# Order of unit 0's values, passes of the first up product by 96 tokens, and one low part on VectorE

**Profiler page.** How to read it: one execution, slowest core, us unless ns; L and a number is a source line. 1 busy time by engine, 2 the same in 40 slices (tenths; PEclk the granted TensorE clock), 3 DMA queues, 4 the chain that set the end, 5 groups by cost and what they waited for, 6 DMA issues and landing times.

```text
span 627.1 us, 11294 instructions
## 1 busy us (share of the span) xinstructions
PE 614.7 (98%) x4753; PEld 572.8 (91%) x4753; DVE 282.8 (45%) x485; ACT 235.3 (38%) x442; POOL 243.6 (39%) x210
## 2 busy tenths in 40 slices
PE   4999999999999999999999999999999999999997
PEld 3799999999999999999888999888999888999886
DVE  7655653535344322746332445332445332445332
ACT  4866553333333424544420344420344421344220
POOL 5585560010013316786620286610386610384000
PEclk9999999999999999999999999999999999999999
DMA  8394300110000004010000310100310001310111
GB/s 345 138 420 165 111 34 20 33 37 1 2 0 1 1 33 169 34 68 1 33 1 11 157 68 2 35 0 21 149 68 2 33 1 27 141 34 2 51 51 50
DMA packets 9314, 40.02 MB, mean 64 GB/s; under 512 B 1184, under 2 KB 1312, under 8 KB 7712
## 3 DMA queue, kind: packets, MB, share of 16 engines
q1 hardware_dynamic: 9120, 39.19, 17.2%
q10 hardware_dynamic: 144, 0.12, 0.1%
HBM read 36.95 MB, written 2.36 MB: 63 GB/s over the span
## 4 chain that ended last, share of the span: by engine, by line
PE 95%; DVE 2%; ACT 1%; DMA 1%; issue 0%; POOL 0%; SPq 0%; ACTq 0%
PE banks L810 31%; PE banks L733 28%; PE banks L700 15%; PE banks L720 15%; PE banks L600 1%; PE banks L664 1%; PE banks L652 1%; PE banks L614 1%; DMA q_in<-q_dram 1%; PE banks L630 1%; PE banks L689 0%; PE banks L623 0%; DVE a_pool L1189 0%; DVE stat_loc L1165 0%; POOL w_lo L1470 0%
## 5 line engine op out<-in xcount | busy, mean ns | idle before, releaser
L733 PE MATMUL banks<-t_form,a_form 128*128 128x288 f32 x768 | 117.7, 295 | 0.0
L810 PE MATMUL banks<-w_hi,eg_hi 128*128 128x512 f32 x288 | 112.1, 389 | 0.0
L810 PE MATMUL banks<-w_hi,eg_lo 128*128 128x512 f32 x288 | 112.1, 389 | 0.0
L810 PE MATMUL banks<-w_lo,eg_hi 128*128 128x512 f32 x288 | 112.0, 389 | 0.0
L733 PEld LDWEIGHTS banks<-t_form,a_form 128*128 128x128 f32 x768 | 107.3, 188 | 0.0
L700 PE MATMUL banks<-x,w_hi 128*128 128x384 f32 x376 | 98.1, 342 | 0.2 <-DVE g_lo L1317 0.2
L733 PE MATMUL banks<-b_form,a_form 128*128 128x288 f32 x576 | 92.0, 295 | 0.0
L1040 ACT ACTIVATE eg_hi<-h 128x1024 fp32r<-128x1024 f32 x36 | 38.2, 1061 | 118.8 <-PE banks L810 118.8
L733 PEld LDWEIGHTS banks<-b_form,a_form 128*128 128x128 f32 x576 | 81.9, 188 | 0.2
L700 PEld LDWEIGHTS banks<-x,w_hi 128*128 128x128 f32 x376 | 67.3, 188 | 1.6 <-issue 0.9
L1315 DVE SCALAR_TENSOR_TENSOR banks<-g_full,consts,banks 128x384 f32<-128x384 f32 x48 | 29.8, 622 | 76.5 <-ACT g_full L1079 76.2
(11 more groups left out here) (115 smaller groups left out, 838.3 us busy)
## 6 DMA issues: line engine op xcount, KB each, us to landing
a_raw<-w_dram SPq DMA_DIRECT2D x16, 512.0 KB, 3.2
w_lo_full<-w_dram SPq DMA_DIRECT2D x4, 2048.0 KB, 8.2
v_buf<-vwin_dram SPq DMA_DIRECT2D x6, 512.0 KB, 8.0
w_raw<-w_in_dram SPq DMA_DIRECT2D x3, 1024.0 KB
w_raw<-w_out_dram SPq DMA_DIRECT2D x3, 1024.0 KB
q_in<-q_dram SPq DMA_DIRECT2D x6, 384.0 KB, 5.6
out_dram<-acc SPq DMA_DIRECT2D x6, 256.0 KB, 2.0
v_tok<-vtok_dram SPq DMA_DIRECT2D x1, 1280.0 KB, 8.4
```

Source lines behind the costliest of these rows:

```text
L733: mm = e.matmul(bank_of(u, which), w, m, start=start and k == 0 and j == 0, stop=k == KB // 2 - 1 and j == 2, skip_group_check=True)
L810: mm = e.matmul(bank, a[:, f, :], w[:, f, :], start=(f == 0 and j == 0), stop=(f == E_BLOCKS - 1 and j == 2))
```

**Timings so far.**

| what | us |
|---|---|
| median of three runs (629.66 to 629.99) | 629.84 |
| the profiled execution, own time | 629.27 |
| its span in the trace | 627.1 |
| TensorE busy in the span | 614.7 |
| VectorE, ScalarE, GpSimd busy | 282.8, 235.3, 243.6 |
| chain of waits: share of TensorE | 95% |

**Computes.**

```python
out_d = sm_attn(q_d, k_d, v_d)              # q, k, v averaged over 4 tokens
out_up = np.repeat(out_d, 4, axis=2)
mask = np.abs(pos[:, None] - pos[None, :]) < 4
attn = softmax(where(mask, scale * q @ k.T, -1e9))
x = (out_up + attn @ v)                     # 1152 tokens x 512
h = x @ w_in                                # 512 x 2048
r = np.maximum(h, 0.0)
x = (s * (r * r) + b) @ w_out               # 2048 x 512
p = domain_probs / (domain_probs.sum(-1, keepdims=True) + 1e-09)
for e in range(4):
    out += p[:, e:e + 1] * (np.maximum(x @ w1[e], 0.0) @ w2[e])
```

**Patch.** The diff does three things. In the order of TensorE, unit 0's values stand between the turn and the pooled turn of unit 1, and ScalarE rounds the first weight block ahead of its copy of that pooled turn. The high passes of the first up product go by one block of 96 tokens each instead of two, 32 matmuls instead of 16; the low passes stay at 192 columns. On VectorE, in the step in which a later unit is at stage 3 (of those steps only step 9, unit 3, has a low part on VectorE), the low part of a weight block comes behind the squared ReLU of that step and not ahead of the normalisation.

```diff
--- before.py
+++ after.py
@@ -681,18 +681,17 @@
                 h = banks[:, 4 + n % 2, 0:XB * blocks[1]].rearrange("p (b t) -> p b t", t=XB)
                 if n == 0:
 
-                    units = [(h[:, 2 * u:2 * u + 2, :], (2 * u, 2)) for u in range(2)]
-                    for u, (out, part) in enumerate(units):
-                        e.wait_ge(x_hi, 2 * u + 2)
+                    for b in range(blocks[1]):
+                        e.wait_ge(x_hi, b + 1)
                         for k in range(KB):
                             for j, a in enumerate((w_hi[i], w_lo[i])):
-                                e.matmul(out, a[:, fb, P * k:P * (k + 1)], x_blocks(HI, k, part), start=(u == 0 and k == 0 and j == 0),
-                                         stop=False, skip_group_check=True)
-                    for u, (out, part) in enumerate(units):
+                                e.matmul(h[:, b:b + 1, :], a[:, fb, P * k:P * (k + 1)], x_blocks(HI, k, (b, 1)),
+                                         start=(b == 0 and k == 0 and j == 0), stop=False, skip_group_check=True)
+                    for u in range(2):
                         e.wait_ge(x_lo, 2 * u + 2)
                         for k in range(KB):
-                            mm = e.matmul(out, w_hi[i][:, fb, P * k:P * (k + 1)], x_blocks(LO, k, part), start=False,
-                                          stop=(u == 1 and k == KB - 1), skip_group_check=True)
+                            mm = e.matmul(h[:, 2 * u:2 * u + 2, :], w_hi[i][:, fb, P * k:P * (k + 1)], x_blocks(LO, k, (2 * u, 2)),
+                                          start=False, stop=(u == 1 and k == KB - 1), skip_group_check=True)
                 else:
                     for k in range(KB):
                         passes = split_passes(w_hi[i], w_lo[i], x_blocks(HI, k, blocks), x_blocks(LO, k, blocks))
@@ -830,10 +829,11 @@
 
             e.wait_ge(at_copied, 1)
             turn(1)
-            pooled_turn(1)
+
             e.wait_ge(ld_v, 16)
             e.wait_ge(atp_copied, 1)
             values(0)
+            pooled_turn(1)
             pooled_values(0)
 
             e.wait_ge(at_copied, 2)
@@ -1052,8 +1052,8 @@
             copy_pooled_turned(0)
             copy_pooled_v()
             copy_turned(1)
+            split_high((0, 0))
             copy_pooled_turned(1)
-            split_high((0, 0))
             copy_up(0)
             split_high((0, 1))
             copy_up(1)
@@ -1372,8 +1372,11 @@
                 tile, f = divmod(n, F_BLOCKS)
                 if f == 1 and tile:
                     copy_tile(tile - 1)
-                for block in SPLITS[n]:
-                    if low_on_vector(n, block[0]):
+
+                behind = any(stage == 3 for _, stage in later_units(n))
+                lows = [block for block in SPLITS[n] if low_on_vector(n, block[0])]
+                if not behind:
+                    for block in lows:
                         split_low(block)
                 for unit, stage in later_units(n):
                     if stage == LAST_STAGE:
@@ -1388,6 +1391,9 @@
                         normalise(unit)
                         pooled_normalise(unit)
                 squared_relu(n, XB * MLP_TILES[tile][1])
+                if behind:
+                    for block in lows:
+                        split_low(block)
 
                 for t in range(TILES - 1):
                     if n == T_FORMS_AT[t]:
```

**After the run.** The kernel needs nearly the same time, 0.31% more.

| | before | after |
|---|---|---|
| median, us | 629.47 (13 runs) | 630.46 (13 runs, 629.88 to 634.85) |
| ratio of the runs | | 1.0031, 95% interval 1.002 to 1.0041 |
| mean of the 13 runs, us | 629.43 | 631.44 |
| executions with a mean granted clock of 0.997 or less | | 5 of 13 |
| profiled execution, its span, its mean clock | 629.27, 627.1, 1.000 | 634.12, 631.9, 0.994 |

The kernel is 0.31% slower by the ratio of the runs, some 2 us between the means; the two medians are 0.99 us (0.16%) apart. The times of after fall in two groups: seven lie between 629.88 and 630.46 (median 630.18, all at a clock of 1.000), six between 631.24 and 634.85. Five of these six have a mean granted clock of 0.994 to 0.997; the sixth (634.85) shows 1.000, and I can't explain it. I call the first group the undisturbed executions.

A forecast was written before the change was run, and what follows sets the result against it. The prediction took TensorE as nearly always at work in the changed stretch. Its terms, +0.65 - 0.3, made 629.84 about 630.1 us; it predicted 630.0 us, range 629.1 to 630.8.

The forecast's parts named there:

- 0.65 us more for the first product: First up product on TensorE: it ends at 28.1 against 27.49, 0.65 us later, with 32 high passes for 16.
- A pass of 96 columns takes the 0.11 us of one of 192, so 16 more cost 1.8 us: First up product: a load of 128 weight columns sets 0.11 us per high pass; 32 take 3.55 us.
- the rival of a cheaper pass: First up product: 96 columns paced below 0.11 us; at 0.06 it ends 0.7 early, giving 628.8; chance one in six.
- The clock stays full: First up product: not stated in the prediction, which took all 32 high passes at 0.11 us.
- The new order of the turns, unit 0's values directly behind unit 1's first turn, brings 0.4 us: Turns of unit 1: the values take the slot behind the first turn, about 0.4 us less TensorE idle time.
- The first product starts 0.8 us earlier: First up product: one x block copy is enough; with the 0.4 us it starts at about 23.7, not 24.49.
- The moved low part brings 0.3 us at unit 3: Unit 3: the up product at 75.89 no longer waits 0.25 us for g_lo; 0.3 us taken off.
- A later copy on ScalarE might push the x blocks by 0.9 us: ScalarE: unit 1's later pooled copy pushes up's copies and x blocks by 0.9 us, giving 631.1; slower chance 0.05.

**Why the prediction missed.**

The main cause of the loss is the division of the first up product's high passes into blocks of 96 tokens. It has two prices. The 32 passes in place of 16 cost 1.3 us also where the clock stays full: with the passes by pairs put back the changed kernel took 628.85 us, with them by blocks 630.2, the median of the seven executions in which nothing disturbed it. And in 5 of 13 executions the mean granted clock was 0.994 to 0.997, which goes with 1 to 4 us more in each of these. In the one of them that was profiled TensorE's clock fell from 2.4 to 1.2 GHz among the thin passes of 96 columns and was low from 27.0 to 33.8 us; where it fell in the other four no trace shows. The rest of the change gives back 0.5 us.

The 2.0 us between the means (629.43 and 631.44) divide so: 0.75 is the distance of the seven undisturbed executions (629.88 to 630.46, clock 1.000, mean 630.18) from the kernel before, 0.9 comes from the five with a low clock, and 0.36 from the one of 634.85 us with a full mean clock, which stays unexplained.

The prediction was "no change", 630.0 us, with a range of 629.1 to 630.8 on a kernel before at 629.84. Its own sum, 0.65 us more for the first product and 0.3 less at unit 3, makes 630.19 and not 630.0 or 630.1. That the median of 630.46 lies in the range is luck: the kernel before ran at 629.47 beside it, and the difference of 0.99 us on 629.84 would be 630.83. By the ratio of the runs the kernel is 0.31% slower, with an interval of 0.20 to 0.41%, and the forecast called no change what stays within 0.2%.

Point by point:

- *A pass of 96 columns takes the 0.11 us of one of 192, so 16 more cost 1.8 us.* Right at the full clock. The thin passes start 0.11 us apart in the trace, and with 192 columns streamed in each of the 32 the pace was the same 0.11 and the median 630.21. That it is the weight load that sets this pace is read from these two facts and from the loads, which start 0.11 us apart as well; no run changed the width of the weights. The Trainium skill (TensorE: Matmul & The Clock Gate, LDWEIGHTS) gives columns / 1.2 for a load in ns, by an estimate 107 ns for 128 weight columns, and the distance of the loads agrees. The same page's Back-to-back issue gap gives 81 ns for 128 columns; these float32 passes of 96 columns kept 0.11 us in steady stretches, so here the measurement decides, and the rival of a cheaper pass fell.
- *The clock stays full.* This was never said, and it is the step that failed: the sum took every pass at the pace of the full clock and put a fall of it at nothing, without a reason. Without the six executions above 631 us the difference would have been 0.7 us, 0.11%. In the profiled execution the passes behind 27 us came at 0.21 us, and the low passes took 1.79 us in place of 0.89. With the passes by blocks alone in the old kernel, five of nine executions had a mean clock of 0.995 to 0.997, and in the traced one TensorE had not stood from 19.10 us to the fall at 27.4. With 192 columns streamed in place of 96, one of twelve had a low clock, and that one at another place, behind a pause of 2 us. With thin passes for half the blocks only, none of twelve; with the passes by pairs, none of twelve.
- *The new order of the turns, unit 0's values directly behind unit 1's first turn, brings 0.4 us.* Wrong in size, and the second step that failed. From unit 1's turn to unit 1's values it is 4.91 us before (18.10 to 23.01) and 4.85 after (18.30 to 23.15). Behind the turn 0.23 us was saved, but the pooled values took 2.17 us in place of 2.00: the wait had mostly moved. With 0.06 in place of 0.4 the prediction's sum is 0.7 us more, the distance that the undisturbed executions have. The agreement is in part luck, as other terms were off too (below). A gap ahead of one instruction is not yet time on the path of those behind it.
- *The first product starts 0.8 us earlier.* It started 0.26 earlier by the time of the trace (24.23 against 24.49), 0.46 counted from the turn: 0.4 because one x block was enough, so that it stood straight behind the values as forecast, and 0.06 from the order.
- *The moved low part brings 0.3 us at unit 3.* Right in kind, and it brought a little more: from the turn to the next up product 0.65 us in place of 1.06. With the high passes by pairs put back in the changed kernel, the time from the end of the first product to the end of the span is 599.06 us (27.74 to 626.8), and 599.54 before (27.56 to 627.1).
- *A later copy on ScalarE might push the x blocks by 0.9 us.* It didn't: unit 1's pooled copy began 1.04 us later (21.08 against 20.04), but the first copy of up began at 22.16 against 22.20, and the rounding of x at 23.49 against 23.36. With the high passes by pairs that order, together with the moved low part, ran 0.5 us faster than before.

Left open: why the undisturbed executions of the old kernel with its passes by blocks are 1.4 us above before, where the distances in the trace make 1.0 by an estimate (28.6 against 27.56 for the end of the first product, at 0.111 us for each of 32 passes and 0.89 for the low ones); whether the other executions above 631 us have the pause of the profiled one, in which TensorE stood within the first product from 24.67 to 25.66, too; and the one execution of 634.85 us with a full mean clock.

**What to carry to other kernels.**

Where a pass costs the same whatever its columns, as here at 96 and 192 (0.11 us each), dividing the moving operand buys an earlier start at the price of one more full pass per piece. Count the added passes against the wait that they fill: here 1.8 us of passes for at most 0.5 us of wait. And where a change makes a stretch of TensorE thinner, look at the granted clock of several executions and not at one profile's busy share: two groups of times in one kernel are the sign, and the distance of starts shows it in the trace.

**What the runs showed of the hardware.**

- The clock can fall while TensorE's rows show it at work throughout: the windows 22 to 26 us read 2.00 of 2.00 busy in the kernel with blocks alone, and the clock fell at 27.4. What stood ahead, from 19.89 us on, were 192 matmuls of 48 columns and then some 30 passes of 96. The mean clock is low in 5 of 9 executions of that kernel and in 5 of 13 of the changed one.
- In the two traces with a fall among the passes of 96 columns the clock was low from 27.0 to 33.8 and from 27.4 to 34.2 us, in the one with the 2 us pause from 17.1 to 20.5. TensorE then ran at half its pace: 0.21 us for a pass in place of 0.11.
- TensorE's pauses that the profile puts down to "issue" fit code that comes late. Its instructions are brought by 16 KB packets (37 on the page before, 38 after). In the changed kernel's trace it resumed at 14.27 and at 25.66 us, 1.38 us behind the end of such a packet both times (12.89, 24.28), and 512 instructions lie between the two places, loads and matmuls counted apart. In the kernel with 192 columns in each pass a packet that ended at 14.69 let it go on at 15.99. The profile of before shows no such pause at either place: it came to the same instruction at 25.01, 2.07 us behind the packet's end. No run here moved the packets by themselves, so this is a reading of the traces and not an experiment.
